# Expert stage: x's columns joined on GpSimd, weights loaded and split by column quarters

**Profiler page.** The page is one execution under the profiler, slowest core; times in us unless marked ns, Lnnn a source line. Parts: engine busy times, 40 slices in busy tenths (PEclk is TensorE's granted clock), DMA queues, the critical chain, the costliest instruction groups (busy, mean ns, idle before and its releaser), DMA issues.

```text
span 1399.3 us, 22646 instructions
## 1 busy us (share of the span) xinstructions
PE 1379.6 (99%) x7777; PEld 1133.7 (81%) x7777; DVE 807.9 (58%) x1498; ACT 683.9 (49%) x1015; POOL 702.0 (50%) x613
## 2 busy tenths in 40 slices
PE   8999999999999999999999999999999999999988
PEld 7888888888888878888888888888888888888876
DVE  7665788777768768777667485850003900075650
ACT  5343443443443534435434212635666666666654
POOL 4542344354353453543333332566667866588753
PEclk9999999999999999999999999999999999999999
DMA  8634152352352343522322222383435984369830
GB/s 247 179 118 153 47 121 83 68 135 62 77 143 55 76 120 69 126 68 55 76 61 46 68 82 62 98 235 91 96 85 102 208 194 91 79 150 241 183 85 20
DMA packets 266157, 152.36 MB, mean 109 GB/s; under 512 B 143036, under 2 KB 241340, under 8 KB 265920
## 3 DMA queue, kind: packets, MB, share of 16 engines
q1 hardware_dynamic: 126016, 99.20, 24.8%
q10 hardware_dynamic: 132000, 32.78, 14.3%
q0 software_dynamic: 8032, 18.93, 4.4%
HBM read 92.34 MB, written 29.43 MB: 87 GB/s over the span
## 4 chain that ended last, share of the span: by engine, by line
PE 89%; DMA 4%; DVE 3%; POOL 2%; issue 1%; ACT 1%; SPq 0%; ACTq 0%; POOLq 0%; DVEq 0%
PE y_ps L886 27%; PE h_ps L870 26%; PE y_ps L993 15%; PE y_ps L1027 15%; PE h_ps L830 2%; PE step_ps L786 1%; DMA shared<-in_w 1%; PE h_ps L1005 1%; DVE weight_parts L1315 1%; DVE weight_parts L1310 1%; POOL g_lo L1883 1%; DMA shared<-shared 1%; PE step_ps L806 1%; DMA shared<-y_dram,slot_entry 0%; POOL list_dram L1890 0%
## 5 line engine op out<-in xcount | busy, mean ns | idle before, releaser
L870 PE MATMUL h_ps<-x_hi_in,weight_parts 128*128 128x512 f32 x1144 | 373.6, 390 | 0.0
L1883 POOL TENSOR_TENSOR g_lo<-g_full,g_hi 128x512 fp32r<-128x512 f32 x144 | 202.7, 1408 | 329.4 <-ACT g_hi L1565 329.4
L886 PE MATMUL y_ps<-weight_parts,g_hi 128*128 128x512 f32 x1152 | 360.1, 394 | 0.8 <-POOL g_lo L1883 0.8
L886 PEld LDWEIGHTS y_ps<-weight_parts,g_hi 128*128 128x128 f32 x1152 | 212.9, 188 | 47.3 <-POOL g_lo L1883 2.2
L870 PEld LDWEIGHTS h_ps<-x_hi_in,weight_parts 128*128 128x128 f32 x1144 | 214.8, 188 | 44.5
L993 PE MATMUL y_ps<-weight_parts,x_hi_in 128*128 (+1 forms) x1032 | 243.6, 392 | 4.7 <-DVE weight_parts L1315 4.7
L1565 ACT ACTIVATE g_hi<-g_full 128x512 fp32r<-128x512 f32 x144 | 90.9, 631 | 297.8 <-PE y_ps L886 205.9
L993 PEld LDWEIGHTS y_ps<-weight_parts,x_hi_in 128*128 128x128 f32 x1032 | 194.5, 189 | 45.8 <-issue 5.5
L886 PE MATMUL y_ps<-weight_parts,g_lo 128*128 128x512 f32 x576 | 224.7, 390 | 0.0
L870 PE MATMUL h_ps<-x_lo_in,weight_parts 128*128 128x512 f32 x572 | 222.6, 389 | 0.0
L1182 DVE TENSOR_SCALAR g_full<-h_ps,alpha 128x512 f32<-128x512 f32 x144 | 107.7, 748 | 189.3 <-PE h_ps L870 186.6
(11 more groups left out here) (233 smaller groups left out, 1762.0 us busy)
## 6 DMA issues: line engine op xcount, KB each, us to landing
shared<-in_w SPq DMA_DIRECT2D x64, 256.0 KB, 3.8
emb_all<-in_w SPq DMA_DIRECT2D x32, 512.0 KB, 4.6
y_dram<-y_rows SPq DMA_DIRECT2D x9, 1024.0 KB, 4.3
shared<-in_q SPq DMA_DIRECT2D x34, 256.0 KB, 2.9
shared<-in_v SPq DMA_DIRECT2D x29, 288.0 KB
x_dram<-shared SPq DMA_DIRECT2D x32, 256.0 KB, 3.3
y_rows<-x_dram SPq DMA_DIRECT2D x32, 256.0 KB, 4.8
shared<-in_k SPq DMA_DIRECT2D x26, 288.0 KB, 3.8
```

The source lines that it names most:

```text
L870: mm = pe.matmul(h_ps[:, f % 2, :], w[:, k, f * P:(f + 1) * P], x[:, k, :], start=(n == 0), stop=(n == 3 * DC - 1))
L886: mm = pe.matmul(y_ps[:, j, :], a[:, f % 2, j * P:(j + 1) * P], w[:, f, :], start=(f == 0 and n == 0), stop=(f == FC - 1 and n == 2))
L1883: pool.tensor_tensor(gl[:, f % 2, :], g_full[:, f % 2, :], gh[:, f % 2, :].bitcast(F32), ALU.subtract).then_inc(gl_done, 1)
```

**Timings so far.**

| What | Value |
|---|---|
| Time, median of 3 runs | 1403.02 us (1402.61 to 1406.02) |
| The profiled execution's own time | 1401.06 us |
| Its span in the profile | 1399.3 us |
| TensorE matmuls busy | 1379.6 us (99%) |
| VectorE busy | 807.9 us (58%) |
| ScalarE busy | 683.9 us (49%) |
| GpSimd busy | 702.0 us (50%) |
| ScalarE, joining x's columns (L1692), from 980 us on | 34 times, 1363 ns each |

**Reference program.**

```python
logits = xn @ en.T / tau
expert_idx = np.argmax(logits, axis=1)
...
for e in range(E):                      # 8 experts, D = 512, F = 1024
    mask = expert_idx == e
    h = np.maximum(x[mask] @ w1[e], 0.0)
    out[mask] = gate_w[mask, None] * (h @ w2[e])
```

**Change tried.** GpSimd joins the planes of x's columns, at the head of its work for a slot; ScalarE keeps the high part. A weight's quarter is now a quarter of its columns (two loads of w1, one of w2), with a semaphore each. VectorE splits a quarter when it is loaded, and SyncE loads a quarter of the next expert when VectorE has split the one in its place; nothing else limits the loads in flight. For expert 1 the loads wait for the whole first weight and then go out together. TensorE still waits for all four quarters.

```diff
+W_LOADED = (16 * (EF // P // PIECES), 16 * (DM // P // PIECES))
...
             def load_expert(r, layer):
...
-                if r:
-                    sp.wait_ge(ready, PIECES * r)
+                if r == 1:
+                    sp.wait_ge(ready, PIECES)
+                elif r:
+                    pass
...
                 for first in range(0, n, P):
                     rows = src[bass.ds(e, 1), :, first:first + P].rearrange("e (c p) n -> p (e c) n", p=P)
-                    turn, before = first // P % 2, W_LOADED[layer] * r + 16 * (first // P // 2)
-                    if r and first >= 2 * P:
-                        sp.wait_ge(e_w_loaded[layer][turn], before)
-                    sp.dma_start(to[:, :, first:first + P], rows).then_inc(e_w_loaded[layer][turn], 16)
+                    piece = first // (n // PIECES)
+                    if r >= 2 and first % (n // PIECES) == 0:
+                        sp.wait_ge(ready, PIECES * (r - 1) + piece + 1)
+                    sp.dma_start(to[:, :, first:first + P], rows).then_inc(e_w_loaded[layer][piece], 16)
...
             def split(r, layer):
+                n = (EF, DM)[layer]
+                src, unit, ready = ((stage1, unit1(r), w1_ready), (stage2, unit2(r), w2_ready))[layer]
+                src, hi, lo = (buf.rearrange("p (c n) -> p c n", n=n)
+                               for buf in (src[:, :], ring[:, unit, 0, :], ring[:, unit, 1, :]))
                 for p in range(PIECES):
-                    split_hi(r, layer, p)
+                    cols = slice(p * (n // PIECES), (p + 1) * (n // PIECES))
+                    dve.wait_ge(e_w_loaded[layer][p], W_LOADED[layer] * (r + 1))
+                    dve.tensor_copy(hi[:, :, cols], src[:, :, cols]).then_inc(e_w_hi, 1)
                     dve.wait_ge(e_w_hi, FIRST_HI + PIECES * (2 * (r - 1) + layer) + p + 1)
-                    split_lo(r, layer, p)
+                    dve.tensor_tensor(lo[:, :, cols], src[:, :, cols], hi[:, :, cols].bitcast(F32),
+                                      ALU.subtract).then_inc(ready, 1)
...
-            def join_columns(n):
-
-                m = n - BY_DMA
-                act.wait_ge(halves_turned, 16 * (m + 1))
-                act.wait_ge(x_lo_cols, n)
+            def joined_hi(n):
+
                 act.wait_ge(hr_done, 2 * (n - 1))
-                bits = xt.rearrange("p k n -> p (k n)").bitcast(U16).rearrange("p (n w) -> p w n", w=2)
-                act.activation(bits, halves_t, ACT.Copy).then_inc(joined, 1)
-                act.wait_ge(joined, m + 1)
+                act.wait_ge(joined, n - BY_DMA + 1)
                 act.activation(xt_hi[:, n % 2, :, :], xt, ACT.Copy).then_inc(x_hi_cols, 1)
...
+            def join_columns(n):
+
+                m = n - BY_DMA
+                pool.wait_ge(halves_turned, 16 * (m + 1))
+                pool.wait_ge(x_lo_cols, n)
+                bits = xt.rearrange("p k n -> p (k n)").bitcast(U16).rearrange("p (n w) -> p w n", w=2)
+                pool.tensor_copy(bits, halves_t).then_inc(joined, 1)
...
             for n in range(EARLY, NSLOT):
+                if BY_DMA <= n + 1 < NSLOT:
+                    join_columns(n + 1)
                 if BY_DMA <= n + 2 < NSLOT:
                     part_rows(n + 2)
```

More of the change, by code:

```diff
@@ L63 @@
 UNITS = 2 * RING
-W_LOADED = (16 * (EF // P // 2), 16 * (DM // P // 2))
 PIECES = 4
+W_LOADED = (16 * (EF // P // PIECES), 16 * (DM // P // PIECES))
 PIECE = W2 // PIECES
@@ L378, in stages @@
         w1_ready, w2_ready, e_w_hi, first_w_hi = (sem(n) for n in ("w1_ready", "w2_ready", "expert_w_hi_done", "first_w_hi"))
-        e_w_loaded = [[sem(f"expert_w{i}_loaded_{n}") for n in range(2)] for i in (1, 2)]
+        e_w_loaded = [[sem(f"expert_w{i}_loaded_{n}") for n in range(PIECES)] for i in (1, 2)]
         early_loaded, entries_loaded, pads_set = sem("early_loaded"), sem("entries_loaded"), sem("pads_set")
@@ L1428, in _ @@
                 tile(i)
-            dve.wait_ge(e_w_loaded[0][0], W_LOADED[0])
-            dve.wait_ge(e_w_loaded[0][1], W_LOADED[0])
+            for p in range(PIECES):
+                dve.wait_ge(e_w_loaded[0][p], W_LOADED[0])
             dve.wait_ge(h_done, FC * NT)
@@ L1437, in _ @@
                 split_lo(0, 0, p)
-            dve.wait_ge(e_w_loaded[1][0], W_LOADED[1])
-            dve.wait_ge(e_w_loaded[1][1], W_LOADED[1])
+            for p in range(PIECES):
+                dve.wait_ge(e_w_loaded[1][p], W_LOADED[1])
             for j in range(TB):
@@ L1471, in _ @@
             for r in range(1, EXP):
-                dve.wait_ge(e_w_loaded[0][0], W_LOADED[0] * (r + 1))
-                dve.wait_ge(e_w_loaded[0][1], W_LOADED[0] * (r + 1))
                 if r >= RING:
@@ L1480, in _ @@
                 split(r, 0)
-                dve.wait_ge(e_w_loaded[1][0], W_LOADED[1] * (r + 1))
-                dve.wait_ge(e_w_loaded[1][1], W_LOADED[1] * (r + 1))
                 if r >= RING:
@@ L1618, in first_hi @@
                 cols = slice(p * PIECE, (p + 1) * PIECE)
-                act.wait_ge(e_w_loaded[layer][0], W_LOADED[layer])
-                act.wait_ge(e_w_loaded[layer][1], W_LOADED[layer])
+                for loaded in e_w_loaded[layer]:
+                    act.wait_ge(loaded, W_LOADED[layer])
                 src, unit = ((stage1, unit1(0)), (stage2, unit2(0)))[layer]
@@ L1812, in _ @@
                 if BY_DMA <= n + 1 < NSLOT:
-                    join_columns(n + 1)
+                    joined_hi(n + 1)
                 if BY_DMA <= n + 2 < NSLOT:
```

**Estimate beforehand.** TensorE was taken to set the time in the expert stage. Earlier loading -3.8 us, stretched splits +2 us and a faster layer 1 of about -1 us summed to -2.8 us: 1400.2 us, range 1396.3 to 1405.0 us.

**Effect.** Run time went up by 0.6%.

The changed kernel took 1409.64 us (median of 15 runs, 1406.80 to 1413.83) against 1402.41 us for the kernel before (15 runs, 1395.92 to 1410.42). The ratio is 1.006, with a 95% interval of 1.0045 to 1.0074: slower by 0.6%. The profiled execution took 1410.72 us, with a span of 1408.9 us.

What follows compares the result with a forecast made beforehand.

Steps and rivals of the forecast that it cites:

- the one wait that counts: Expert stage, layer 1 of the last expert: TensorE waits 4.7 us until VectorE has split w1's last quarter; other engines' work hidden.
- GpSimd has the time: GpSimd's slots: it waited about 1.85 us each for ScalarE's high part, so a copy like the 1.06 us parting fits.
- VectorE's splits stretch: The two w1 splits in the last expert's chain: each 1 us longer beside GpSimd work, 2 us taken back.
- The slow layer 1 behind the wait: Last expert, first layer 1 after the wait: 7.33 us against 5.44 us; a shorter wait may return some of 1.9 us.
- The other side: Load bursts delay transposes and gathers, or late low parts cost TensorE 0.2 us a slot: about 1409 us; slower, chance 0.14.
- The predicted 3.8 us: Last expert's w1: quarters start its load some 8 us earlier, so VectorE's 3.84 us idle before the split comes off.

**Why the prediction was wrong.**

The prediction was 1400.2 us, a gain of 2.8 us, with 1396.3 to 1405.0 us as its range; the changed kernel took 1409.64 us against 1402.41 us, 0.6% slower.

**The cause.** The slowdown comes from the join of x's columns on GpSimd, and it comes where VectorE splits a weight at the same time. The join moved alone made the kernel 1.19% slower (1419.2 against 1401.87 us). With the splits cut to a few columns, the same kernel was 0.31% faster than before (1398.47 against 1402.84 us), though some 2 us less than the wait for the last expert's w1 (4.7 us) and the slow layer 1 behind it (1.9 us) would give back without splits. The loads and splits by quarters alone made no measurable difference (1402.18 against 1401.87 us).

**How it acts.** Before, GpSimd did two instructions in a row (a low part of h, the parting), then idled until ScalarE had joined and rounded x's columns, and VectorE went on in that gap. With the join, GpSimd has four in a row with no gap. A cast of VectorE that overlapped the two took 3.44 us; with the join moved alone it overlapped the four and took 5.82 us, and in the changed kernel subtractions of 1.23 us went up to 6.17 us. From 980 us on, VectorE's split instructions sum to 135.3 us before (44.7 + 37.4 + 30.6 + 22.6, by line and buffer) and 168.6 us after (61.9 + 47.0 + 36.0 + 23.7). In eleven rows of the changed kernel VectorE was held in this way, for up to 4.8 us, and GpSimd lost nothing: its row took 4.8 us, as without a split. The Trainium skill, in "SBUF — State Buffer", section "Who interferes with whom", says that a VectorE instruction in a two-port mode and GpSimd exclude each other, whichever issues first having the shared ports for its whole instruction while the other fully blocks, and that a VectorE instruction with two inputs in SBUF contends with a GpSimd instruction that reads SBUF. The trace agrees that the two hold each other up, but not on who comes first, as far as its records tell: the cast of 5.82 us began 0.48 us ahead of GpSimd's row and still ended 0.56 us behind it.

**And the other way round.** In four more rows (at 1116.8, 1256.2, 1329.3 and 1355.1 us) the two engines took turns, one instruction each, and GpSimd paid: in the row at 1256.2 us join, parting and subtraction took 1.81, 2.00 and 1.70 us, against 1.35, 1.03 and 1.28 us, and the four rows took 6.4 to 6.8 us instead of 4.8 us. GpSimd's round from join to join then lasted up to 13.5 us, over TensorE's slot of 11.36 us, and the low part came late: 6.6 us of waits at layer 1 from 970 us on, of which 6.2 us (2.08, 1.47, 1.90 and 0.73 us) come right behind these four rows. Why a row goes one way or the other stays open. In the eight slots from 972 to 1063 us and the eight from 1135 to 1226 us, with the join but without a split, TensorE did not wait at all.

**Step by step:**

- *TensorE sets the time, and the one wait that counts is 4.7 us for the last expert's w1.* Right, and VectorE no longer waited for that load. From the start of the split of the w1 before it, when TensorE had released the place (at 1294.69 us before), until the last w1 was split it took 44.5 us before, 40.2 us with the quarters alone, 52.6 us with the join alone and 43.2 us with both: the quarters took off the 4 us that were expected, and the join put 3 us of them back. That TensorE did not wait for this w1 any more has a second reason: it came to the last expert 43.8 us after that start, and not 39.9 us, held up on its way by the late low part (1.90 us) and the slow layer 1 behind it. Without these it would have waited some 3 us again, an estimate (43.2 less 39.9 us).
- *GpSimd has the time, since it waited 63 us in 34 slots for ScalarE's high part.* This step failed. Those 1.85 us a slot were a mean over all slots, raised by three gaps of 3.3 to 7.2 us at the end. In the two stretches with splits (1069 to 1117 and 1229 to 1332 us) the fifteen gaps were 0 to 1.97 us, 1.1 us in the mean, less than the join's 1.40 us; in the others, nearly all of 1.9 to 2.0 us, the join did fit. The gaps were also the time in which VectorE got through. The idle time fell to 2.0 us, and the waits of 6.6 us for the low part are new.
- *VectorE's splits stretch by about 1 us each, two of them on the path.* The mechanism was right, the size was not: 33.3 us more over 12 whole splits, 2.8 us each, and the two on the path took 16.9 instead of 10.4 us and 15.4 instead of 12.3 us in the changed kernel, 9.5 us more and not 2 us. With the old order of loads the first of these also holds up the load, which starts when the split before it ends: with the join alone that split took 17.7 us, the last w1 started loading 18.4 us after the start of that split instead of 11.2 us, and TensorE waited 10.3 us for it. With the quarters that wait is gone, which fits the smaller loss of the full change (0.6%, against 1.19% with the join alone).
- *The slow layer 1 behind the wait (7.33 against 5.44 us) may be given back in part.* It was not: 7.32 us behind a wait of 1.90 us. From 1337.6 to 1340.9 us, in that layer 1, the granted clock was 0.50, that is 1.2 instead of 2.4 GHz, as it was 0.52 from 1339.6 to 1343.0 us before; a shorter wait was followed by the same low clock.
- *The other side: bursts, or late low parts, at 1409 us.* The late low parts were named, and the time was met within 1 us, but by luck: the prediction had 0.2 us in each slot, and they came as five waits of 0.45 to 2.08 us in the stretches of the splits.

**Where the quarters' gain went.** The predicted 3.8 us did not show when the quarters ran alone. In that run's profile TensorE waited 9.5 us for h, because ScalarE stood 11.0 us for transposes, one of which took 11.6 us to land where 7.0 us was the longest before. But that execution took 1411.27 us, 9 us above the median of its runs. With at most two loads of a weight in flight, the quarters gained 4.0 us (1398.87 against 1402.84 us) and the wait for h was 3.0 us. That the bursts of loads delay the transposes is therefore likely, not shown, and the longest transpose does not tell: it took 10.2 us with the loads held back too, and 9.6 and 8.9 us in the two runs with the join on GpSimd and the loads as before, with and without splits. The Trainium skill, in "DMA: Bandwidth & Descriptors", section "Queues, rings and completion order", says that each DMA engine goes round its queues packet by packet, draining a whole packet before it turns to the next; transposes that take longer beside more weight packets would fit this, but no run here shows the order of packets. In the changed kernel TensorE's waits for h are 2.8 us (0.5 us before). The bursts are not needed for these: with the join alone and the loads as before they are 2.6 us, and a weight load takes 4.3 us to land in the median of the changed kernel, as before (4.2 us), where the quarters alone had 6.2 us.

**What stays open.** How much of the 0.6% the bursts carry was not isolated, since the join with quarters and two loads in flight was not run. The kernel before was not run with its splits cut, so what the join costs without them, some 2 us, is an estimate. The profile's accounts fit only roughly: TensorE's waits grew by 6.0 us (5.2 to 11.2 us) and the span by 9.6 us; a part of the rest is that a layer 1 right behind a wait takes 5.7 us or more instead of 5.60 us, and 0.6 us had come up before the expert stage.

**What to carry to other kernels.**

Before work goes to GpSimd, look at what VectorE does beside it: the gaps in GpSimd's line, in which it waits for another engine, can be what lets VectorE through, and closing them can stretch a VectorE instruction by a whole row of GpSimd's (1.23 to 6.17 us here). Take slack from the stretch where the engine is fullest, not as a mean over all slots. And when a load is freed to start earlier, try it with few loads in flight too: here the quarters gained 0.31% with two in flight and nothing measurable without a limit, though the two intervals overlap.

**What was not expected of the hardware.**

- VectorE can be held through a whole row of GpSimd instructions, not one: 3.44 us for a cast beside two, 5.82 us beside four, 0.69 us alone. So can a small one: with the splits cut, a cast of 128x16 took 5.36 us beside a row of four, 0.17 us in the median. In four of fifteen rows beside a split of the changed kernel the two engines took turns instead, and GpSimd's row took 6.4 to 6.8 us, not 4.8 us.
- The wait of 1.90 us and the wait of 4.68 us were both followed by some 3.4 us at half the clock (0.50 and 0.52 granted), so that layer 1 took 7.32 and 7.33 us. A wait of 10.31 us in the run with the join alone had the low clock inside it and after it (0.51 from 1350.8 to 1360.8 us), and layer 1 took 8.20 us. A wait of 2.08 us at 1123.84 us of the changed kernel had nothing of the kind behind it (layer 1 in 5.75 us by its records).
- Transposes in the run with the quarters alone had a median of 3.5 us to landing, less than the 3.7 us before, and a maximum of 11.6 against 7.0 us: the median says nothing of such a wait. Nor is the maximum steady: it was 9.6 us with the join moved alone and the loads as before.
